# Attention between the steps of an expert layer: probabilities turned in four transfers a block, queries loaded per unit

### What does this kernel compute?

```python
k_p = k.reshape(B, H, 72, 8, D).mean(axis=3)
v_p = v.reshape(B, H, 72, 8, D).mean(axis=3)
scores = matmul(q, k_p.T) / sqrt(D)
attn = softmax(scores)                      # 72 columns a head
x = matmul(attn, v_p)                       # -> (4608, 512)
h = x @ w_in                                # first layer
g = where(h > 0, h, exp(min(h, 0)) - 1)
x = g @ w_out
h = x @ w2_in                               # second layer
g = (a0 + a1*h + a2*h^2 + a3*h^3) / (1 + |b0|*|h| + |b1|*h^2 + 1e-6)
out = g @ w2_out
```

### Which lines change?

The probabilities are transposed with the last 8 columns of each head repeated, so that one transfer brings back a block (three stores and one load instead of three and four). The scores of the blocks move to steps -1, 2 and 5 (-1 is the last step of the unit before), the turning to 2, 5 and 8, and the turned block is read at 5, 8 and 11 as before. Queries are loaded for a whole unit, in 16 transfers spread over steps 7, 9, 10 and 11, where 12 transfers a block were issued before. Key and value pieces have steps of their own for the load and for the sum, and a value piece comes in two transfers. A buffer of the second layer (`gb_lo1`) now shares its place with `x2_sb`.

```diff
-QINC = 16 * 4 * NTR
-PT_IN = 16 * 4
+NBT = NAT * NTR
+QINC = 16 * 16
+PT_IN = 16
-KV_AT = [(0, 2), (0, 5), (0, 8), (0, 9), (0, 10), (0, 11), (0, 14), (0, 15), (1, 2), (1, 5), (1, 8)]
-SC_STEPS = [0, 3, 6]
+KV_POOL = [(0, 1), (0, 4), (0, 6), (0, 8), (0, 9), (0, 12), (0, 13), (0, 15), (1, 1), (1, 4), (1, 7)]
+KV_LOAD = [(0, 0), (0, 0), (0, 4), (0, 7), (0, 7), (0, 10), (0, 10), (0, 13), (0, 14), (1, 0), (1, 4)]
+SC_STEPS = [-1, 2, 5]
+Q_STEPS = [7, 9, 10, 11]
...
-    p_dram = nc.dram_tensor("p_t", (2 * H + NR, TR, AT), F32, kind="Internal").ap()
-    p_main = p_dram[0:2 * H, :, :].rearrange("(m a) c t -> (a c) m t", m=KT)
-    p_rem = p_dram[2 * H:, :, :].rearrange("g c t -> c g t")
+    p_dram = nc.dram_tensor("p_t", (4 * NPT, TR, AT), F32, kind="Internal").ap()
+    p_load = p_dram.rearrange("(m a) c t -> (a c) m t", m=NPT)
...
-            def load_q(b, r):
-                if not (isinstance(b, int) and 6 * b + r < NAT + 2):
-                    sp.wait_ge(qt_done, b * 6 + (r - 1))
-                for j in range(4):
-                    for i in range(NTR):
-                        first_t = (r % 6) * AT + i * TR
-                        src = q[bass.ds(b + r // 6, 1), j // 2::2, first_t:first_t + TR,
-                                (j % 2) * TR:(j % 2 + 1) * TR]
-                        sp.dma_start(q_raw[j * TR:(j + 1) * TR, r % 2, :, i, :],
-                                     src.rearrange("b m t d -> (b t) m d")).then_inc(q_in[r % 2], 16)
+            def load_q(bn, half, hh, dh):
+                one = slice(bn, bn + 1) if isinstance(bn, int) else bass.ds(bn, 1)
+                j = 2 * hh + dh
+                for m in range(KT):
+                    src = q[one, 2 * m + hh, half * UN:(half + 1) * UN, dh * TR:(dh + 1) * TR]
+                    sp.dma_start(q_raw[j * TR:(j + 1) * TR, m, :].rearrange("t (i d) -> t i d", d=TR),
+                                 src.rearrange("b (i t) d -> (b t) i d", t=TR)).then_inc(q_in, 16)
...
-                sp.dma_start(pt_lo[:, 0:KT, cols].bitcast(F32), p_main).then_inc(pt_in, 16)
-                for c in range(3):
-                    sp.dma_start(pt_lo[c * TR:(c + 1) * TR, KT:NPT, cols].bitcast(F32), p_rem
-                                 ).then_inc(pt_in, 16)
+                sp.dma_start(pt_lo[:, :, cols].bitcast(F32), p_load).then_inc(pt_in, 16)
...
-                    if f in (0, 4, 8):
-                        r = 3 * (half + 1) + 2 + f // 4
-                        if not (known and 6 * b + r >= NAT * NU):
-                            load_q(b, r)
                     if f - 3 in SC_STEPS:
                         turn_probs(b, half, SC_STEPS.index(f - 3))
+                    if f in Q_STEPS and not (known and 2 * b + half == NU - 2):
+                        c = Q_STEPS.index(f)
+                        if c == 0:
+                            sp.wait_ge(qt_done, b * 6 + (3 * half + 6))
+                            sp.sem_inc(sp_waited, 1)
+                        load_q(b + 1, half, c // 2, c % 2)
...
 (TensorE, unit)
-                        if f == 15 and half == 0 and not (known and b == PAIRS - 1):
+                        if f == 14 and half == 0 and not (known and b == PAIRS - 1):
                             keys_transpose(b)
...
+                    if f == NF - 1 and 2 * b + half < NU - 2:
+                        scores(b + half, 1 - half, 0)
...
 (ScalarE, prob_hi)
-                    raw = pt_lo[:, 0:KT, cols].bitcast(F32)
-                    raw_r = pt_lo[0:AT, KT:NPT, cols].bitcast(F32)
+                    nc.scalar.copy(pt_hi[:, :, cols], pt_lo[:, :, cols].bitcast(F32)).then_inc(pt_hi_done, 1)
+                    return
...
 (VectorE, prob_transpose)
-                nc.vector.transpose(prob_t[0:AT, H * SMAIN:].rearrange("p (h s) -> p h s", h=H), rem
-                                    ).then_inc(prob_t_done, 1)
+                for g in range(NR):
+                    cols = slice(H * SMAIN + g * P, H * SMAIN + (g + 1) * P)
+                    four = rem[:, 4 * g:4 * g + 4, :].rearrange("p (o h) s -> p o h s", o=1)
+                    last = nc.vector.transpose(prob_t[0:AT, cols].rearrange("p (a h s) -> p a h s", a=4, h=4),
+                                               four.to_broadcast([AT, 4, 4, SREM]))
+                last.then_inc(prob_t_done, 1)
...
 (VectorE, unit)
-                        if f - 5 in SC_STEPS:
-                            prob_lo(b, half, SC_STEPS.index(f - 5))
+                        if f - 6 in SC_STEPS:
+                            prob_lo(b, half, SC_STEPS.index(f - 6))
```

More of the change, by code:

```diff
@@ L44 @@
 NPIECE = NC + NPT
-KV_INC = [16] * (NC + KT) + [48] * NR
+KV_INC = [16] * NC + [32] * KT + [48] * NR
 KV_CUM = [sum(KV_INC[n] for n in range(j % 2, j + 1, 2)) for j in range(NPIECE)]
@@ L133, in build @@
     k2 = nxt("k2", [ROWS], F32)
-    q_raw = nxt("q_raw", [2, KT, NTR, TR], F32)
+    q_raw = nxt("q_raw", [KT, NBT * TR], F32)
     q_t = nxt("q_t", [KT, AT], F32)
     prob = nxt("prob", [ROWS], F32)
-    prob_t = nxt("prob_t", [ROWS], F32)
+    prob_t = nxt("prob_t", [4 * NPT * TR], F32)
     ident = nxt("ident", [P], F32)
@@ L149, in build @@
     g_a = nxt("g_a", [2, UN], F32)
+    x2_at = at[0]
     x2_sb = nxt("x2_sb", [KT, UN], F32)
-    gb_lo1 = nxt("gb_lo1", [2, TB], F32R)
     assert at[0] <= nc.sbuf_usable_end
     gb_hi = [place("gb_hi0", [2, TB], F32R, reg_r + 16384), place("gb_hi1", [2, TB], F32R, reg_f)]
-    gb_lo = [place("gb_lo0", [2, TB], F32R, reg_r + 20480), gb_lo1]
+    gb_lo = [place("gb_lo0", [2, TB], F32R, reg_r + 20480), place("gb_lo1", [2, TB], F32R, x2_at)]
     r_b = place("r_b", [2, TB], F32, reg_f + 4096)
@@ L192, in build @@
     coef_in = sem("coef_in")
-    q_in = [sem(f"q_in{i}") for i in range(2)]
+    q_in = sem("q_in")
     kv_in = [sem(f"kv_in{i}") for i in range(2)]
@@ L306, in load_piece @@
                 elif j < NC + KT:
-                    m = j - NC
-                    src = v_heads[one, 2 * m:2 * m + 2, 0:SMAIN, :]
-                    sp.dma_start(dst, src.rearrange("b h s n -> (b h) s n")).then_inc(landed, 16)
+                    for e in range(2):
+                        src = v_heads[one, 2 * (j - NC) + e, 0:SMAIN, :].rearrange("b s n -> (b s) n")
+                        sp.dma_start(dst[e * SMAIN:(e + 1) * SMAIN, :], src).then_inc(landed, 16)
                 else:
@@ L363, in unit @@
                 for f in range(NF):
+                    kv = [] if known and b == PAIRS - 1 else [j for j in range(NPIECE) if KV_LOAD[j] == (half, f)]
+                    if half == 0 and f < 9:
+                        for j in kv:
+                            load_kv(b, j)
                     if f == 0 and not first:
@@ L376, in unit @@
                         continue
-                    if f in (0, 4, 8):
-                        r = 3 * (half + 1) + 2 + f // 4
-                        if not (known and 6 * b + r >= NAT * NU):
-                            load_q(b, r)
                     if f - 3 in SC_STEPS:
                         turn_probs(b, half, SC_STEPS.index(f - 3))
[L383 to L388, removed]
+                    if f in Q_STEPS and not (known and 2 * b + half == NU - 2):
[4 more added lines that the diff above has]
+                        load_q(b + 1, half, c // 2, c % 2)
+                    if half == 1 or f >= 9:
+                        for j in kv:
+                            load_kv(b, j)
             for j in range(NPIECE):
@@ L399, in _ @@
                 load_w(c)
-            load_q(0, 3)
+                if c > 0:
+                    load_q(0, 1, (c - 1) // 2, (c - 1) % 2)
             sp.dma_start(coef[:, 0:4], coef_a.partition_broadcast(P)).then_inc(coef_in, 16)
@@ L404, in _ @@
                 load_w(c)
-                if c == PRE_W + 2:
-                    load_q(0, 4)
             unit(0, 0)
@@ L631, in _ @@
             up_a(0, 0, 1, first_w=True)
+            scores(0, 0, 0)
             for b in range(PAIRS):
@@ L779, in unit @@
                     if not last:
-                        if f - 5 in SC_STEPS:
-                            prob_hi(b, half, SC_STEPS.index(f - 5))
+                        if f - 6 in SC_STEPS:
+                            prob_hi(b, half, SC_STEPS.index(f - 6))
                         if f == 12:
@@ L787, in unit @@
                     if not last and not (known and b == PAIRS - 1):
-                        if half == 0 and f == 15:
+                        if half == 0 and f == 14:
                             keys_out(b)
@@ L907, in q_transpose @@
             def q_transpose(b, half, i):
-                r = 3 * (half + 1) + i
-                dve.wait_ge(q_in[r % 2], b * (3 * QINC) + QINC * ((r - 1) // 2))
+                dve.wait_ge(q_in, b * (2 * QINC) + QINC * (half + 1))
                 dve.wait_ge(scores_psum, att_no(b, half, i))
-                nc.vector.transpose(q_t[:].rearrange("p c t -> p (c t)"),
```

(28 more changed lines are left out.)

### Where does the old version spend its time?

One profiled execution on the slowest core, in us unless ns is written; L12 is line 12 of the kernel. 1 busy time (PEld: TensorE's weight loads), 2 busy tenths in 40 slices (PEclk: granted clock), 3 DMA queues, 4 the chain that ended last, 5 costly groups with the idle time before them and its releaser, 6 DMA issues. The chain is left out here.

```text
span 1915.0 us, 31102 instructions
## 1 busy us (share of the span) xinstructions
PE 1776.4 (93%) x10400; PEld 1603.1 (84%) x10400; DVE 1258.8 (66%) x2163; ACT 942.5 (49%) x1797; POOL 529.8 (28%) x529
## 2 busy tenths in 40 slices
PE   4888989898899889889989999999999999999998
PEld 4888988898799789889989978788888888888887
DVE  4765655665564565556555488777777777777775
ACT  2433333233233333333333577767776767777675
POOL 1232222222222222222222323223232323232322
PEclk6999999999999999999999999999999999999999
DMA  5522222321222222223221510101101010101000
GB/s 138 159 66 44 68 67 47 74 67 48 64 66 52 61 62 65 65 40 81 62 43 33 185 60 1 44 1 45 37 9 45 0 44 0 44 0 44 0 23 23
DMA packets 246806, 99.36 MB, mean 52 GB/s; under 512 B 198544, under 2 KB 223120, under 8 KB 246672
## 3 DMA queue, kind: packets, MB, share of 16 engines
q1 hardware_dynamic: 246672, 97.69, 19.4%
HBM read 68.79 MB, written 28.83 MB: 51 GB/s over the span
## 5 line engine op out<-in xcount | busy, mean ns | idle before, releaser
L1175 POOL TENSOR_TENSOR ga_lo<-g_a,ga_hi 128x288 fp32r<-128x288 f32 x256 | 213.1, 832 | 747.0 <-ACT ga_hi L711 747.0
L529 PE MATMUL hid<-xa_hi,w_hi 128*128 128x288 f32 x1024 | 311.9, 305 | 40.2 <-DVE g_a L991 28.6
L1181 POOL TENSOR_TENSOR gb_lo<-g_b,gb_hi 128x512 fp32r<-128x512 f32 x144 | 189.2, 1314 | 536.8 <-ACT gb_hi L754 536.8
L529 PE MATMUL hid<-xa_hi,w_lo 128*128 128x288 f32 x1024 | 304.9, 298 | 0.0
L529 PE MATMUL hid<-xa_lo,w_hi 128*128 128x288 f32 x1024 | 304.4, 297 | 0.0
L705 ACT ACTIVATE e_a<-e_a 128x288 f32<-128x288 f32 x256 | 113.4, 443 | 370.9 <-DVE e_a L983 370.4
L542 PE MATMUL acc<-ga_hi,w_hi 128*128 128x288 f32 x1024 | 291.8, 306 | 3.4 <-ACT ga_hi L711 3.2
L543 PE MATMUL acc<-ga_hi,w_lo 128*128 128x288 f32 x1024 | 289.3, 303 | 0.0
L529 PEld LDWEIGHTS hid<-xa_hi,w_hi 128*128 128x128 f32 x1024 | 194.7, 190 | 46.0 <-DVE g_a L991 32.1
L579 PE MATMUL acc<-w_hi,gb_hi 128*128 128x512 f32 x576 | 229.3, 398 | 3.7 <-ACT x_sb L719 2.5
L564 PE MATMUL hid<-xb_hi,w_lo 128*128 128x512 f32 x576 | 227.4, 395 | 0.0
(11 more groups left out here) (122 smaller groups left out, 3380.7 us busy)
## 6 DMA issues: line engine op xcount, KB each, us to landing
p_t<-prob_t SPq DMA_DIRECT2D x135, 72.0 KB, 2.2
x_t<-x_sb SPq DMA_DIRECT2D x64, 144.0 KB, 3.0
xb_lo<-x_t SPq DMA_DIRECT2D x9, 1024.0 KB, 5.0
out<-out_sb SPq DMA_DIRECT2D x36, 256.0 KB, 2.0
q_raw<-in_q SPq DMA_DIRECT2D x540, 16.0 KB, 1.7
pt_lo<-p_t SPq DMA_DIRECT2D x45, 192.0 KB, 2.3
kv_raw<-in_k SPq DMA_DIRECT2D x32, 256.0 KB, 3.9
kv_raw<-in_v SPq DMA_DIRECT2D x32, 256.0 KB
```

The source lines that it names most:

```text
L529: last = mm(hid[f % 2][:, 0:UN], w[:, f, c * P:(c + 1) * P], x[half][:, c, :], start=(n == 0), stop=(n == 3 * KT - 1))
L1175: nc.gpsimd.tensor_tensor(ga_lo[:, f % 2, :], g_a[:, f % 2, :], ga_hi[:, f % 2, :].bitcast(F32), ALU.subtract).then_inc(ga_lo_done, 1)
L1181: nc.gpsimd.tensor_tensor(gb_lo[f // 2 % 2][:, f % 2, :], g_b[:, f % 2, :], gb_hi[f // 2 % 2][:, f % 2, :].bitcast(F32), ALU.subtract).the ...
```

### How fast was the old version?

| | before |
|---|---|
| median of 3 runs | 1919.73 us (1917.97 to 1921.07) |
| profiled execution | 1916.77 us, span 1915.0 us |
| PE busy | 1776.4 us, 93% |
| DVE busy | 1258.8 us, 66% |
| ACT busy | 942.5 us, 49% |
| POOL busy | 529.8 us, 28% |
| mean granted TensorE clock | 0.971 |
| p_t<-prob_t | 135 transfers, 72.0 KB each |
| pt_lo<-p_t | 45 of 192.0 KB and 135 of 24.0 KB |
| q_raw<-in_q in the stage | 540 transfers, 16.0 KB each |

### Did it help?

The kernel now needs 7.3% less time.

The changed kernel takes 1780.77 us (median of 4 runs, 1778.54 to 1782.0) against 1920.28 us for the kernel before (median of 4); the ratio is 0.9274, with a 95% interval of 0.9258 to 0.929. The forecast was 1855 us with 1828 to 1886, so the direction held and the size did not: 65 us were expected and 139.5 came.

What follows compares the result with a forecast made beforehand. It took TensorE, busy 86 to 93%, to bound the expert stage, roughly the first 1,050 us. From 1919.7 us it took 58 for stalls and 10 for the clock, and added 3 for VectorE crowding: 1855 us, range 1828 to 1886.

Steps and rivals of the forecast that it cites:

- The prediction's mechanism: Expert stage: one queue issues everything, probabilities return late, VectorE waits 80.2 us for pt_hi, so TensorE stalls.
- the clock's return: Expert stage: about 4% clock loss over 800 us is 30 us; perhaps a third returns, 10 us.
- the stalls: TensorE's waits for g_a, vb_rem and pt_lo: three quarters of 71.8 us go, 54 us; over the stage perhaps 58.
- The crowding of VectorE: Step 5, shift of the scores plus pt_lo, with two replicating transposes added: about 3 us given back.
- the way to a slower kernel: Steps 4 and 5 overfill VectorE in all 15 units, 2 us a unit net loss, about 1950 us; chance 0.04.
- The transfers saved: Returning transfers cut from four to one, query transfers from 36 to 16 a unit, the latter some 11 us less issue.

### Why was the prediction right in direction and wrong in size?

The main cause of the gain: the return of the probabilities from DRAM missed the step at which VectorE wanted it, since one in-order queue issued everything and was late; VectorE's in-order stream then held up what TensorE needed, and TensorE's clock was halved behind the stalls. Three parts of the change put that right together: with queries loaded per unit, value pieces in two transfers and one step of lead the kernel takes 1779.77 us, as with the whole change, and none of the three alone takes off more than 27.8 us. The changed kernel and the run with the three parts have no stretch at half clock in the stage (the first layer with its attention).

Times below are compared with the kernel before as measured beside each, 1920 to 1926 us. The last two columns are of the traced execution: TensorE's idle time in the stage, and the time that it was granted half its clock there.

| parts of the change | time, us | less than before, us | idle, us | half clock, us |
|---|---|---|---|---|
| none (the kernel before) | 1920.28 | | 101 | 72 |
| one step of lead alone | 1920.44 | 3.4 | 109 | 99 |
| queries per unit alone | 1900.33 | 23.5 | 85 | 79 |
| value pieces in two transfers alone | 1896.08 | 27.8 | 99 | 61 |
| queries and values | 1852.59 | 71.3 | 60 | 61 |
| queries, values and lead | 1779.77 | 146.5 | 18 | 0 |
| all but the lead | 1816.01 | 110.2 | 39 | 34 |
| the whole change | 1780.77 | 139.5 | 20 | 0 |

The prediction's mechanism held. What failed is its sum, at three terms: the clock's return, which it put at 10 us (39 us of busy time went), the stalls, which it put at 58 us (81 us of idle time went), and the start, which it left out (15 us).

- **The mechanism was read rightly.** The prediction traced TensorE's waits to VectorE's waits for the turned probabilities and these to the one queue. Between 200 and 1000 us VectorE waited 80.2 us for their high part before, 5.2 us with the three parts in, and not at all with the whole change, and TensorE's stalls go with these waits. What it did not see is that the lateness seems to feed itself: with queries and values alone the queue waited 178.7 us, between 200 and 900 us, for sums of key and value pieces that VectorE had yet to make, and one step of lead brought this to 73.3 us.
- **The clock was the term sized worst.** The prediction read the loss as 30 us over 800 us and gave back a third, 10 us. All of the low clock went: busy time for the same matmuls fell by 39.2 us in the stage, of which the half-clock stretches (64.9 us busy at half clock) account for 32 us. Half clock follows a stall (0.57 granted in the 4 us behind one of 2.25 us, 1.00 in the 6 us before). It does not go in step with idle time, as the table shows: with queries alone idle time fell by 16 us and half clock did not fall, and it was gone only where no stall of 2 us was left.
- **The stalls were discounted, and some were left out.** The prediction let three quarters of 71.8 us of stalls under three names go, 58 us over the stage. Over the whole span the three names fell from 79.9 to 9.7 us, by 70 us: g_a (what the first layer gives to the product behind it), vb_rem (the last part of the values) and pt_lo (the low part of the turned probabilities). The other 11 us of idle time went mostly under names that the prediction did not count, as xa_lo, the low part of the attention's output (7.6 us between 200 and 1000 us, none after).
- **The start was left out of the sum.** The prediction does not mention that a value piece comes in two transfers. In one transfer it came every 5.2 us at 49 to 52 GB/s, and the first layer could not begin before the values were there. With only this changed, the first matmul of the first layer starts at 43.4 us instead of 57.3 us, 14 us that no term of the sum held. The DMA share of one tenth in that stretch, beside about 200 GB/s just before, was to be read from the trace of the kernel before.
- **The crowding of VectorE did not come.** 3 us were set aside for it, and the way to a slower kernel rested on steps 4 and 5. In the changed kernel TensorE has no wait for g_a left, which comes from VectorE at every step, and the two replicating transposes of a block took 0.46 us together.
- **The transfers saved were partly the wrong ones.** The prediction counted one return transfer for four as a saving. With queries, values and lead changed and the four transfers kept, the kernel takes 1779.77 us, no more than with the whole change. Without the lead, that saving and the new steps of the key and value loads together are worth about 37 us; their shares were not told apart.

The sum set right: 81 us of idle time and 39 us of busy time in the stage, 15 us at the start, nothing in the second layer (820.8 us in both), together 135 us of span; forecast were 58, 10 and none, less 3.

Left open: the 7 us of busy time in the stage that the granted clock does not explain; how the return transfer and the new steps of the loads share the 37 us; and whether the lead would do with only one of the other two parts, which was not tried.

### What carries over to other kernels?

When most stalls come from one late chain, do not discount them one by one: ask whether the chain will meet its deadline after the change. Here, once it did, 70 of the 80 us of its stalls went, and the low clock behind them with them; as long as it did not, a step of lead bought 3.4 us, against 73 us on top of the other two parts. The clock did not come back in proportion to the idle time either: it was fully back only where no stall of 2 us was left in the stage, so count the stalls of about that length that will remain. And look at the DMA share while a single large transfer is awaited: a share of one tenth at 50 GB/s was the sign here of a transfer with two heads outermost, and two transfers with rows outermost took 14 us off the start.

### What did the runs show of the hardware?

- A transfer of 256 KB with two heads outermost moved at 49 to 52 GB/s with a tenth of the engines busy, 5.2 us each; as two transfers of 128 KB with 64 rows outermost, the changed kernel has a median of 3.3 us to landing.
- In the loop, the queue's time for one issue did not grow with the transfer's size: twelve query transfers of 16 KB took 6.47 us before, 0.54 us each; in the changed kernel three stores of 96 KB took 1.50 us, 0.50 us each, and one load of 288 KB took 0.39 us (timeline of its queue, below). At the start it was otherwise: the queue took 11.15 us to issue the four single value transfers, and 7.50 us for the eight of half the size.

```profile
591.48 1.50 SPq L324 DMA_DIRECT2D p_t<-prob_t  x3
594.73 0.39 SPq L332 DMA_DIRECT2D pt_lo<-p_t  x1
```

- In the stage of the kernel before, nine of twelve idle gaps of TensorE of 1.98 to 2.30 us had a stretch at half clock behind them, beginning at most 1.7 us after the gap, and so had all ten of 2.90 us and more, but none of the four of 2.34 to 2.64 us; so the length of one gap does not settle it. None of the gaps in the changed kernel's stage, up to 1.81 us, had one; in the changed kernel without the step of lead, two of 1.85 and 1.86 us had.
